# Attention, soft mixture of experts and a gated feed-forward layer on one core: the first projection's weights loaded in column groups

**Trace summary.** The page is one execution under the profiler, slowest core; times in us unless marked ns, Lnnn a source line. Parts: engine busy times, 40 slices in busy tenths (PEclk is TensorE's granted clock), DMA queues, the critical chain, the costliest instruction groups (busy, mean ns, idle before and its releaser), DMA issues.

```text
span 476.4 us, 12214 instructions
## 1 busy us (share of the span) xinstructions
PE 432.9 (91%) x5151; PEld 324.0 (68%) x5151; DVE 261.7 (55%) x502; ACT 199.6 (42%) x365; POOL 2.8 (1%) x14
## 2 busy tenths in 40 slices
PE   2687788878999859999799999999999999999996
PEld 2555565656633327888588888888888888888885
DVE  2367777867521058886644464446444644464443
ACT  2256464646221137555334444444444444444441
POOL 2000000000000000000000000000000000000000
PEclk9899999999999887999999999999999999999999
DMA  7889999999889990000200020002000200020002
GB/s 290 310 335 418 419 417 418 419 420 429 354 329 422 422 410 6 2 1 1 89 0 1 0 89 0 0 0 88 0 0 0 88 0 0 0 87 2 0 1 88
DMA packets 13508, 75.71 MB, mean 159 GB/s; under 512 B 2224, under 2 KB 2224, under 8 KB 9392
## 3 DMA queue, kind: packets, MB, share of 16 engines
q1 hardware_dynamic: 13488, 75.44, 39.1%
HBM read 69.14 MB, written 6.29 MB: 158 GB/s over the span
## 4 chain that ended last, share of the span: by engine, by line
PE 79%; DMA 12%; DVE 4%; issue 3%; ACT 2%; SPq 0%; DVEq 0%; ACTq 0%
PE bank L961 19%; PE bank L962 19%; PE bank L963 19%; DMA v_win<-in_v 7%; PE bank L952 5%; DMA ring<-in_w_in 4%; PE bank L886 3%; PE bank L726 3%; PE bank L709 2%; PE bank L740 2%; PE bank L718 2%; PE bank L910 2%; PE bank L834 1%; DMA qkT<-in_qk 1%; PE bank L771 1%
## 5 line engine op out<-in xcount | busy, mean ns | idle before, releaser
L961 PE MATMUL bank<-wo_hi,g_hi 128*128 128x512 f32 x384 | 152.4, 397 | 3.3 <-DVE y_out L664 2.5
L962 PE MATMUL bank<-wo_lo,g_hi 128*128 128x512 f32 x384 | 151.8, 395 | 0.0
L963 PE MATMUL bank<-wo_hi,g_lo 128*128 128x512 f32 x384 | 150.7, 393 | 0.0
L648 DVE TENSOR_TENSOR sqr<-relu 128x512 f32<-128x512 f32 x96 | 66.4, 692 | 107.6 <-ACT relu L408 107.3
L408 ACT ACTIVATE relu<-bank 128x512 f32<-128x512 f32 x96 | 57.4, 598 | 159.2 <-PE bank L952 155.4
L961 PEld LDWEIGHTS bank<-wo_hi,g_hi 128*128 128x128 f32 x384 | 72.6, 189 | 21.5 <-DVE y_out L664 3.2
L963 PEld LDWEIGHTS bank<-wo_hi,g_lo 128*128 128x128 f32 x384 | 72.7, 189 | 16.7
L962 PEld LDWEIGHTS bank<-wo_lo,g_hi 128*128 128x128 f32 x384 | 72.7, 189 | 16.2
L652 DVE TENSOR_TENSOR g_lo<-sqr,g_hi 128x512 fp32r<-128x512 f32 x96 | 66.6, 693 | 4.1
L411 ACT ACTIVATE g_hi<-relu 128x512 fp32r<-128x512 f32 x96 | 61.0, 635 | 3.1
L952 PE MATMUL bank<-comb,wh 128*128 (+1 forms) x96 | 39.3, 412 | 2.7 <-DVE wh L631 2.5
(11 more groups left out here) (110 smaller groups left out, 300.3 us busy)
## 6 DMA issues: line engine op xcount, KB each, us to landing
ring<-in_w SPq DMA_DIRECT2D x16, 1024.0 KB, 10.9
qkT<-in_qk SPq DMA_DIRECT2D x16, 876.0 KB, 8.6
v_win<-in_v SPq DMA_DIRECT2D x16, 780.0 KB, 10.7
ring<-in_w SPq DMA_DIRECT2D x5, 2048.0 KB, 13.5
w_first<-in_w SPq DMA_DIRECT2D x3, 2048.0 KB, 13.3
out<-y_out SPq DMA_DIRECT2D x24, 256.0 KB, 2.1
ring<-in_w_out SPq DMA_DIRECT2D x4, 1024.0 KB, 19.9
ring<-in_w_in SPq DMA_DIRECT2D x4, 1024.0 KB, 14.8
```

Of the source, the lines that this page charges most:

```text
L648: nc.vector.tensor_tensor(sqr[:, f % 2], relu[:, f % 2], relu[:, f % 2], ALU.mult).then_inc(sqr_ready, 1)
L961: nc.tensor.matmul(bank[t][:], g_hi[:, f % 4, cols], wo_hi[:, f], start=(f == 0), stop=False)
L962: nc.tensor.matmul(bank[t][:], g_hi[:, f % 4, cols], wo_lo[:, f], start=False, stop=False)
L963: last = nc.tensor.matmul(bank[t][:], g_lo[:, f % 4, cols], wo_hi[:, f], start=False, stop=(f == KF - 1))
```

**Timings so far.**

- time, median of 3 runs: 477.13 us (476.46 to 479.96)
- the profiled execution's own time, and its span: 478.18 us, 476.4 us
- TensorE (PE) busy: 432.9 us, 91%
- VectorE (DVE) busy: 261.7 us, 55%
- ScalarE (ACT) busy: 199.6 us, 42%
- DMA traffic: 75.71 MB, mean 159 GB/s
- DMA rate in the first 15 of 40 equal slices (11.9 us each), GB/s: 290 310 335 418 419 417 418 419 420 429 354 329 422 422 410
- DMA rate in slice 16: 6
- matmuls of the output, lines 961 to 963, busy: 152.4, 151.8, 150.7 us

**Computes.**

```python
# 1. attention in chunks of 32 tokens, 4 batches, 8 heads, 768 tokens, head size 64;
#    a chunk sees 16 tokens to its left, 8 to its right and 8 memory tokens
# 2. soft mixture of experts: x 3072 x 512, 8 experts of 4 slots, F = 1024
logits = x @ phi                                  # 3072 x 32
d = softmax(logits, over tokens)
slot_input = (d.T @ x).reshape(E, S_per_e, D)
for e in range(E):
    slot_out[e] = np.maximum(slot_input[e] @ w1[e], 0.0) @ w2[e]
x = softmax(logits, over slots) @ slot_out        # 3072 x 512, from only 32 rows
# 3. feed-forward layer, 512 -> 2048 -> 512
h = x @ w_in
r = np.maximum(h, 0.0)
y = (s * (r * r) + b) @ w_out
```

**Change tried.** Three parts.

1. w_in is laid out in 4 column groups of 512 columns and loaded in that form, each followed by a quarter of w_out, and each with a place freed by the experts' weights earlier in the ring. A column group is all that its columns of `wh` need. For a piece of columns (128, 384, 512, 512, 512), `partial` puts the products of the four feature tiles in four bands of 32 partitions, ScalarE copies them, and `folded` multiplies them by a 0/1 matrix, which adds the four bands and repeats the sum in all four. ScalarE then writes the high parts to all bands, and VectorE subtracts them in the two lower bands in one operation. The first two pieces are made before the first block of the last layer, the other three inside it. The low parts of `comb` are now written to bands 1 and 3 by two operations instead of one over bands 2 and 3.
2. w1 is loaded one unit sooner (`load_up(0)` before the loop).
3. w1's pieces are laid out by features, and `up` announces its first half (`up_half`), so that a piece of w2 may start as soon as half of a ring slot is free.

```diff
-            for n in range(UNITS):
+            load_up(0)
+            for n in range(UNITS):
                 if n + NQ + 1 < UNITS:
                     load_qk(n + NQ + 1)
-                load_up(n)
+                if n + 1 < UNITS:
+                    load_up(n + 1)
...
                 if i >= 3:
-                    sp.wait_ge(hid_made, (i - 3) // 2 + 1)
+                    sp.wait_ge(up_half if i % 2 == 1 else hid_made, (i - 3) // 2 + 1)
                 sp.dma_start(w2_at[i], w2[i]).then_inc(w2_loaded[i], 16)
...
-            load_out(0)
-            for f in range(FK):
-                if f == 2:
-                    sp.wait_ge(hid_made, EXP // 2)
-                sp.dma_start(w_in_at[:, f * F2:(f + 1) * F2], w_in[f * P:(f + 1) * P]).then_inc(wi_loaded[f], 16)
-            for i in range(1, 4):
-                load_out(i)
+            for g in range(NG):
+                if g % 2 == 0:
+                    sp.wait_ge(hid_made, 3 + g // 2)
+                sp.dma_start(w_in_at[:, g * 2048:(g + 1) * 2048], w_in[g]).then_inc(wi_loaded[g], 16)
+                load_out(g)
...
+            def part_copy(k):
+                first, count = PIECES[k]
+                act.wait_ge(part_made, k + 1)
+                nc.scalar.activation(part[:, first % 512:first % 512 + count], bank[PART_B[k]][:, 0:count], ACT.Copy
+                                     ).then_inc(part_ready, 1)
+            def wh_high(k):
+                first, count = PIECES[k]
+                act.wait_ge(wh_made, k + 1)
+                nc.scalar.activation(wh[:, first:first + count], bank[WH_B[k]][:, 0:count], ACT.Copy
+                                     ).then_inc(wh_hi, 1)
...
-            for f in range(4):
-                wo_low(f)
-                if f > 0:
-                    column_sum(f)
+            wo_low(0)
+            wo_low(1)
+            wh_low(0)
+            wh_low(1)
             for f in range(KF):
...
                 low(f, f)
-                if f >= 4:
+                if f < 2:
+                    wo_low(f + 2)
+                if f % 4 == 1 and f // 4 + 1 < NG:
+                    wh_low(f // 4 + 2)
+                if f > 0:
                     column_sum(f)
...
+            def partial(k):
+                first, count = PIECES[k]
+                g = first // 512
+                pe.wait_ge(wi_loaded[g], 16)
+                for f in range(FK):
+                    last = nc.tensor.matmul(bank[PART_B[k]][f * SLOTS:(f + 1) * SLOTS, 0:count], eoutT[:, f],
+                                            w_in_g[:, g, f, first % 512:first % 512 + count], start=True, stop=True)
+                last.then_inc(part_made, 1)
+            def folded(k):
+                first, count = PIECES[k]
+                pe.wait_ge(part_ready, k + 1)
+                nc.tensor.matmul(bank[WH_B[k]][:, 0:count], fold[:], part[:, first % 512:first % 512 + count],
+                                 start=True, stop=True).then_inc(wh_made, 1)
+            idle(3, 3)
             pe.wait_ge(eoutT_ready, EXP // 2)
-            for f in range(FK):
-                pe.wait_ge(wi_loaded[f], 16)
-                for g in range(4):
-                    last = nc.tensor.matmul(bank[6][g * SLOTS:(g + 1) * SLOTS, :], eoutT[:, f],
-                                            slot[:, f, g * 512:(g + 1) * 512],
-                                            start=(f == 0), stop=(f == FK - 1))
-            last.then_inc(wh_made, 1)
+            partial(0)
+            partial(1)
+            idle(7, 1)
+            folded(0)
+            folded(1)
...
+                    if first and f % 4 == 0 and f // 4 + 1 < NG:
+                        partial(f // 4 + 2)
+                    if first and f % 4 == 1 and f // 4 + 1 < NG:
+                        folded(f // 4 + 2)
...
+            pe.wait_ge(comb_lo, 2 * B + 2)
+            idle(7, 5)
+            pe.wait_ge(wh_lo, 1)
+            hidden(0, 0, 0)
             pe.wait_ge(wh_lo, 2)
-            pe.wait_ge(comb_lo, 2 * B + 2)
-            hidden(0, 0, 0)
             hidden(1, 0, 1)
+            idle(7, 6)
```

More of the change, by code:

```diff
@@ L41, in build @@
     NF = FF // 512
-    F2 = w_in.shape[1]
+    NG = w_in.shape[0]
+    F2 = NG * 512
     KF = F2 // P
@@ L76, in build @@
     sel = sb("sel", [P, SLOTS])
+    fold = sb("fold", [P, P])
     sel_w = sb("sel_w", [P, SLOTS])
@@ L120, in build @@
     wo_lo = sb("wo_lo", [P, KF, 512], F32R, base=m)
-    wh = sb("wh", [P, F2], F32R, base=m)
     HSLOT = SLOT // 2
@@ L134, in build @@
     colsum = sb("colsum", [P, 512], base=r)
+    part = sb("part", [P, 512], base=r)
     b_mat = sb("b_mat", [P, P], base=r)
     assert r[0] <= ring_at + 5 * 4 * HSLOT
+    r = [ring_at + 7 * 4 * HSLOT]
+    wh = sb("wh", [P, F2], F32R, base=r)
+    assert r[0] <= ring_at + 4 * 4 * SLOT
+    r = [ring_at + 4 * SLOT]
     sqr = sb("sqr", [P, 2, BLK], base=r)
@@ L140, in build @@
     relu = sb("relu", [P, 2, BLK], base=r)
-    assert r[0] <= ring_at + 4 * 4 * SLOT
+    assert r[0] <= ring_at + 2 * 4 * SLOT
     assert max(a[0], m[0], e[0]) <= nc.sbuf_usable_end
@@ L191, in build @@
         w2_loaded = [sem(f"w2_loaded{i}") for i in range(EXP)]
-        wi_loaded = [sem(f"wi_loaded{i}") for i in range(FK)]
+        wi_loaded = [sem(f"wi_loaded{i}") for i in range(NG)]
         wo_loaded = [sem(f"wo_loaded{i}") for i in range(4)]
+        fold_ready = sem("fold_ready")
         slotT_cleared = sem("slotT_cleared")
         slotT_made, slotT_ready = sem("slotT_made"), sem("slotT_ready")
+        up_half = sem("up_half")
         hid_made, hid_ready, hidT_made, hidT_ready = (sem(n) for n in ("hid_made", "hid_ready", "hidT_made", "hidT_ready"))
         eout_made, eout_ready, eoutT_made, eoutT_ready = (sem(n) for n in ("eout_made", "eout_ready", "eoutT_made", "eoutT_ready"))
+        part_made, part_ready = sem("part_made"), sem("part_ready")
         wh_made, wh_hi, wh_lo = (sem(n) for n in ("wh_made", "wh_hi", "wh_lo"))
@@ L211, in build @@
         W_OUT = 0
+        PIECES = [(0, P), (P, 512 - P)] + [(g * 512, 512) for g in range(1, NG)]
+        PART_B, WH_B = (0, 2, 6, 6, 6), (1, 3, 7, 7, 7)
         SB, TB, OB = (0, 1), (2, 3), (4, 5)
@@ L294, in _ @@
                                         ).then_inc(ident_ready, 1)
-            for g in range(GROUPS):
+            for g in range(REP):
                 pool.wait_ge(ident_ready, 4 + NF + g)
@@ L298, in _ @@
                                         pattern=[[-1, SLOTS]], channel_multiplier=1).then_inc(ident_ready, 1)
-            pool.wait_ge(ident_ready, 4 + NF + GROUPS)
+            pool.wait_ge(ident_ready, 4 + NF + REP)
+            nc.gpsimd.tensor_copy(fold[:].rearrange("p (r s) -> p r s", r=REP),
+                                  sel[:].unsqueeze(1).to_broadcast([P, REP, SLOTS])).then_inc(fold_ready, 1)
             nc.gpsimd.memset(slotT[:], 0.0).then_inc(slotT_cleared, 1)
@@ L415, in wo_high @@
                 nc.scalar.activation(wo_hi[:, f], raw[:, f], ACT.Copy).then_inc(wo_hi_ready, 1)
-            act.wait_ge(eout_made, 2)
-            for f in range(4):
-                wo_high(f)
+            wo_high(0)
+            wo_high(1)
+            for k in range(2):
+                part_copy(k)
+            for k in range(2):
+                wh_high(k)
             for f in range(KF):
-                if f < 4:
-                    wh_high(f)
-                else:
+                if f >= 4:
                     wo_high(f)
                 square(f, f)
+                if f < 2:
+                    wo_high(f + 2)
+                if f % 4 == 0 and f // 4 + 1 < NG:
+                    part_copy(f // 4 + 2)
+                if f % 4 == 1 and f // 4 + 1 < NG:
+                    wh_high(f // 4 + 2)
             with act.Fori(1, NB) as n:
@@ L518, in combine_low @@
                 at_col = b * S + h * HALF * P
-                cols = comb[2 * SLOTS:P, at_col:at_col + HALF * P]
-                nc.vector.tensor_tensor(cols, bank[RB][2 * SLOTS:P, 0:HALF * P], cols.bitcast(F32), ALU.subtract
-                                        ).then_inc(comb_lo, 1)
+                for i in (1, 3):
+                    rows = slice(i * SLOTS, (i + 1) * SLOTS)
+                    cols = comb[rows, at_col:at_col + HALF * P]
+                    low_part = nc.vector.tensor_tensor(cols, bank[RB][rows, 0:HALF * P], cols.bitcast(F32), ALU.subtract)
+                low_part.then_inc(comb_lo, 1)
             nc.vector.memset(neg_max[:], -LOWEST).then_inc(stats_set, 1)
@@ L622, in _, with wh_low @@
                                       ).then_inc(eoutT_ready, 1)
[L624 to L632, removed]
+            def wh_low(k):
+                first, count = PIECES[k]
+                cols = wh[2 * SLOTS:P, first:first + count]
+                dve.wait_ge(wh_hi, k + 1)
+                nc.vector.tensor_tensor(cols, bank[WH_B[k]][2 * SLOTS:P, 0:count], cols.bitcast(F32), ALU.subtract
+                                        ).then_inc(wh_lo, 1)
```

(58 more changed lines are left out.)

**Effect.** Slower: a run takes 0.72% more time than it did.

| | before | after |
|---|---|---|
| median, 20 runs each | 478.24 us (475.06 to 480.61) | 481.17 us (478.56 to 484.83) |
| ratio to before | | 1.0072, 95% interval 1.0051 to 1.0094 |
| span of the profiled execution | 476.4 us | 482.2 us |
| experts' first matmul starts | 128.62 | 133.21 |
| first output matmul starts | 179.56 | 178.30 |

The profiled execution of the changed kernel took 484.02 us, near the slow end of its runs, so its distance to the one of before (5.8 us) is more than that of the medians (2.9 us).

The account below looks back on a forecast made before the run. The prediction took the last layer's start to be bound by transfers, then TensorE as the limit, so the first block's end counts. Gains 10.5 - 3.6 + 1 + 1, about 9 us, gave 468.0 us, range 464.5 to 472.0.

Parts of the forecast that it names:

- the forecast 10.5: Start of the last layer's outputs: first output near 169 us instead of 179.56, 10.5 us earlier.
- the half of 4.5 us that was forecast: Transfers from 119 to 143 us: slow rate costs about 4.5 us; w2's places freed by halves and sooner w1 return about half.
- the 1 us that was counted: First output tile, at half clock (0.51): a full clock would return 2.5 us, of which 1 us was counted.
- three partial and fold pairs for 3.6 us: First block of the last layer: three added pairs cost 1.2 us each with switching, 3.6 us in all.
- the way to the other side: First block: VectorE's added work and in-order fold waits hold TensorE half a microsecond or more per tile, giving 479 us.
- about 5 us for partial, copies, fold, parts and hidden: Between the last down's transposes (2.5 us) and the first output: these steps take about 5 us, so outputs start near 169.
- the 161.7 that the sum took: Last down, before the last layer: starts near 158 us and ends near 161.7 us.
- the earlier w1 ends the attention some 1 us sooner: Attention: loading w1 sooner may end it some 1 us sooner, counted as a 1 us gain.
- The rival that VectorE's doubled operations for comb's low parts put off the attention: Attention; a rival from the experiments: two narrower VectorE operations add 0.56 us eight times; no chance given.

**Why the prediction was wrong.**

**The outcome.** Two things made it. First, the column groups bring the first output forward and lose all of it again inside the first block of the last layer. From the experts' first matmul to the first output it took 45.1 us instead of 50.9, 5.8 us less; the first block took 56.4 us instead of 50.3, 6.1 us more, because the three pairs of `partial` and `folded` in it, which make the remaining columns of `wh`, cost 8.5 us. With w1's loads put back in their old places and the rest of the change kept, the kernel was level with before (ratio 1.0018, 0.9982 to 1.0053): outputs 5.2 us sooner, not the forecast 10.5, and a block 6.1 us longer. Second, loading w1 one unit sooner costs time: alone, on the kernel before, it made 1.0036 (1.0008 to 1.0065), 1.7 us. In the changed kernel it accounts for most of the 1.0072, which is 1.0018 without it.

**What the forecast had right.** The wait for w_in went, and so did the wait of the last `down` for w2 (3.64 us at full clock instead of 5.34). With w2's places freed by halves, the first piece of w2 that waits for one is issued 2.0 us behind the experts' first matmul, in all five profiles (131.01 behind 129.03 with w1 in its old place); in the three without the halves it is 3.7 us (132.32 behind 128.62 before). That is 1.7 us, somewhat under the half of 4.5 us that was forecast from the halves and the sooner w1 together. The halves were not run alone. The first output tile ran at the full clock (1.00 against 0.51), worth more than the 1 us that was counted: without the pairs the block took 47.9 us against 50.3 before, 2.4 us less.

**First step that failed: three partial and fold pairs for 3.6 us.** They cost 8.5 us: without them in the block (the hidden tiles then use the first 512 columns) it took 47.9 us instead of 56.45, and the time fell by 8.9 us by the ratios, to a median of 468.9 us. The term was mis-sized in two parts.
- The matmuls. A pair is 0.99 us for `partial` and 0.87 us for the fold in the chain, 5.6 us for three; with the matmuls alone in the block it took 52.8 us, 4.9 us more than without. The forecast read the 0.87 us of the column sums in the chain before as two matmuls. The program makes one call there, which the profile records as two, so one float32 matmul of 512 columns, as the fold is, takes all of it, and only 0.3 us of the 1.2 is left for `partial` and switching. A `partial` is four float32 matmuls of 512 columns in bands of 32, and the kernel before had a row for just that: `up` makes 16 of them (32 records) in 3.64 us, so four cost 0.9 us.

```profile
128.62 3.64 PE L886 MATMUL bank<-ring,slotT 128*32 128x512 f32 x32
```

The Trainium skill, "FP8 and Floating Point Precision", section TensorE Precision Notes, says that true FP32 takes four passes through the array. The traces agree: the float32 fold of 512 columns takes 0.87 us in the chain, the output matmuls of 512 columns in the faster form 0.24 us (at 202.06), a ratio of 3.6.

- The waits. Behind each fold TensorE waits, 3.0 us in three places in the changed kernel; with the copies and subtractions left out there is no such wait, and the block is 3.7 us shorter. The fold at 181.55 releases ScalarE's copy (182.45), that VectorE's subtraction (183.07), and only behind it, in VectorE's order, come a column sum, the square and the low part (185.13) for which the output at 185.97 waits. The forecast had this as the way to the other side, at half a microsecond or more per tile; it was about one microsecond at three of sixteen tiles. VectorE's other moved work (low parts of w_out, column sums) costs nothing measurable: it was all in the 47.9 us block.

**Second step: about 5 us for partial, copies, fold, parts and hidden, so that outputs start near 169.** It took 8.8 us from the last `eoutT` copy to the first output at 178.30. In the chain of the changed kernel 1.28, 0.61, 1.11 and 1.34 us of that are filler matmuls, which stand between `partial`, fold and the hidden tiles in TensorE's program, and the granted clock read 0.63 from 170 to 174 us. With the fillers taken out (and w1 in its old place) the stretch took 5.7 us instead of 8.9, close to the estimate, with the granted clock at 1.00 throughout; in a kernel with the fillers in which the clock stayed at 1.00 too it took 7.4 us. So the fillers are some 1.7 us; the other 1.4 to 1.5 us go with the lower clock. The diff showed the fillers, and the sum had no term for them. In the time that gain has not been shown: 1.0014 against 1.0018, each with some 0.003 to either side. The last `down` was nearer the forecast: with w1 in its old place it ended at 162.9 us, 1.2 us behind the 161.7 that the sum took.

**Third step: the earlier w1 ends the attention some 1 us sooner.** The sign was wrong. The low rate of transfers in the first slices was read as free room for a sooner w1. But with w1 sooner one of its pieces is issued at 7.6 us, and TensorE's first long waits grew: alone on the kernel before, from 2.60 to 3.80 us and from 1.18 to 2.08 us. What follows them is late: the fifth load of q and k was issued at 26.09 to 26.22 us in the two kernels with the sooner w1, at 23.55 in the kernel before, and the experts started at 130.72 and 133.21 instead of 128.62. The later start is not made up, since from 36 to 90 us the queue moves 407 to 421 GB/s in both. What TensorE waited for is not a load of q, k or v: both waits lie inside a run of matmuls (behind 15 and 18 of 96 records) in which the program has no wait. In all eight profiles every such wait of over 1 us in the first 27 us, 17 in all, ended 2.2 to 2.6 us behind the start of a 16 KB transfer on the queue that the page of the profile calls "instruction" (15.26 and 20.17 us before, 16.20 and 22.28 with the sooner w1). In sum these waits are 5.4 and 5.9 us in the two kernels with the sooner w1, 3.5 to 4.8 us in the other six. That TensorE waited for its own instructions, and that the piece of w1 held them up, fits these times; it was not tested. The rival that VectorE's doubled operations for comb's low parts put off the attention does not account for it: with them and w1 in its old place the experts started at 126.92 to 131.15 in four profiles, and the time was level with before. And there is no fixed price for a piece: w1 one unit later than before gained nothing (0.9997, 0.9975 to 1.0019).

**The sum again, for the profiled executions:** 4.6 us later into the experts, 5.8 us gained up to the first output, 6.1 us lost in the first block, and 1.0 us in the rest, where the changed kernel's clock was 0.72 from 236 to 242 us: 4.6 - 5.8 + 6.1 + 1.0 = 5.9, against a span longer by 5.8 us. The first and last of these vary from execution to execution; the medians differ by 2.9 us. With w1 in its old place the first output came 5.2 us sooner, the full clock in the first tile gave 2.4 us, the pairs took 8.5 us, and 5.2 + 2.4 - 8.5 = -0.9: the column sums came 0.9 us later than before, as measured.

**What stays open:** how much of the 4.6 us is the sooner w1 in that one profile (four profiles whose code is the same up to there differ by up to 4.2 us), why TensorE's first waits grow with it, and whether the column groups with w1 in its old place cost up to half a per cent or gain a little.

**What to carry to other kernels.**

When work is taken out of a wait and put into a stretch that TensorE bounds, price each matmul there by a row of the same type, columns and packing, and follow the engine order behind it: one fold of 0.87 us cost another microsecond because the next tile's low part stood behind its copies. A low transfer rate is not free room: look what TensorE waits for in that stretch, also where the profile names no load, before you issue something else into it. And count fillers as work on the path once the waits that they filled are gone.

**What the runs showed of the hardware that was not expected.**

- Without 30 filler matmuls between the experts and the last layer the granted clock read 1.00 from 160 to 178 us, with TensorE busy for 3.06 of 4 us in the emptiest window (170 to 174). With them it fell to half (0.50) for a part of the stretch in three of four profiles, so that it read 0.70 from 166 to 170 us in one of them, and stayed at 1.00 in the fourth. The Trainium skill, "TensorE: Matmul & The Clock Gate", section What's actually happening, says that the gate follows how busy TensorE has been recently; these five profiles bear out that short gaps need not lower it, and not that fillers kept it up here.
- The attention's end varies from profile to profile by some 4 us without an edit ahead of it: the experts started at 126.92, 129.03, 130.26 and 131.15 us in four kernels whose programs are the same up to there. A single profile does not settle a difference of that size.
- TensorE stood idle for up to 3.8 us inside runs of matmuls that wait for nothing in the program, in the first 27 us of all eight profiles, and each of these waits ended 2.2 to 2.6 us behind the start of a 16 KB transfer on the "instruction" queue. The profile's chain shows them as "issue" only.
